# Expert rows gathered by sorted token number instead of scattered and reloaded, and sorted inside the first expert's loop

## The diff under test

- Attention also writes each finished tile of rows to DRAM (`x_rows`) on SyncE's queue, behind the loads of the same step, and waits for all 24 stores at its end. The token number is put into column 384 of each row at the start of attention.
- Routing no longer leaves each row's place: it turns places into the list of token rows in sorted order (`source`), and the gates into sorted order, with one-hot tiles and 24 + 24 small fp16 matmuls. Its GpSimd program issues the first 6 gathers before the block ends.
- The experts block gathers the sorted rows from `x_rows` with 24 indirect DMAs, tile by tile, with no scatter and no reload. Three tiles are gated, transposed and split before expert 0 starts; the other 21 are sorted inside its steps 0 to 6, three a step, and gated one step ahead.
- Expert 0 starts when its three pieces of `w1` are split. The other pieces of experts 0 and 1 are split two a step in its loop.
- The registers with each expert's first tail, number of tails and first column are loaded inside the loops instead of in front of them.

The core of the diff (GpSimd's and ScalarE's parts of the same steps are cut where they mirror what is shown):

```diff
+            def keep_rows(it):
+                sp.wait_ge(s_o, it.n + 1)
+                sp.dma_start(x_rows[P * it.n:P * it.n + P, :], xrows[:, it.n, :]).then_inc(s_kept, 16)
 
...
                 keys, nxt, rows_of = it.after(SQUARE + B), it.after(B), it.after(KQ)
+                if it.n == 0:
+                    sp.wait_ge(s_tok, 3)
                 if it.n >= 0 and nxt.exists():
                     sp.wait_ge(s_r, it.n + 1)
                     load_v(nxt)
...
                 if 2 * B <= keys.n < NT:
                     sp.wait_ge(s_ksq, keys.n - B + 1)
                     load_norm_keys(keys)
+                if it.n >= 0:
+                    keep_rows(it)
 
             each_item(-SQUARE, body)
+            sp.wait_ge(s_kept, 16 * NT)
 
...
+MID = NTOK // 2
+
+
+RING = 8
+AHEAD = 6
+
+
+def gather_tile(nc, pool, pers, x_rows, s_row, t):
+
+    need(pool, s_row[t % RING], 16 * (t // RING))
+    nc.gpsimd.indirect_dma_start(
+        out=pers["xrows"][:, t, :], out_offset=None,
+        in_=x_rows, in_offset=bass.IndirectOffsetOnAxis(ap=pers["source"][:, t:t + 1], axis=0)).then_inc(s_row[t % RING], 16)
+
+
...
+            def onto_tiles(of):
+                return of.unsqueeze(2).to_broadcast([P, NT, NT])
+
+            pool.wait_ge(s_at, 1)
+            nc.gpsimd.tensor_tensor(moved[:, :, 0], at_tile[:], onto_tiles(number[:]), ALU.mult).then_inc(s_mn, 1)
+            pool.wait_ge(s_g16, 2)
+            for a in range(2):
+                nc.gpsimd.tensor_tensor(moved[:, :, 1 + a], at_tile[:], onto_tiles(gate_16[:, a]),
+                                        ALU.mult).then_inc(s_mg, 1)
+            pool.wait_ge(s_src, 1)
+            for t in range(AHEAD):
+                gather_tile(nc, pool, pers, x_rows, s_row, t)
 
...
             pe.wait_ge(s_oh, 1)
...
+            pe.wait_ge(s_mn, 1)
+            for t in range(NT):
+                if t % LANES == 0:
+                    pe.wait_ge(s_al, t // LANES + 1)
+                last = nc.tensor.matmul(lt_bank[0][:, 0:NT], at_lane[:, t, :], moved[:, t, 0, :],
+                                        start=t == 0, stop=t == NT - 1)
+            last.then_inc(s_np, 1)
+            pe.wait_ge(s_mg, 2)
+            for t in range(NT):
+                last = nc.tensor.matmul(lt_bank[1][:, 0:2 * NT], at_lane[:, t, :],
+                                        moved[:, t, 1:3, :].rearrange("p a t -> p (a t)"), start=t == 0, stop=t == NT - 1)
+            last.then_inc(s_gp, 1)
 
...
+            link(nc.vector.tensor_copy(pos_i[:, 0], pos_f[:]))
+            nc.vector.tensor_scalar(pos_i[:, 2], pos_i[:, 0], 7, None, ALU.logical_shift_right).then_inc(s_pi, 1)
+            nc.vector.tensor_scalar(pos_i[:, 1], pos_i[:, 0], P - 1, None, ALU.bitwise_and).then_inc(s_pi, 1)
+            dve.wait_ge(s_pi, 2)
+            nc.vector.tensor_tensor(at_tile[:], lane[:, 0:NT].unsqueeze(1).to_broadcast([P, NT, NT]),
+                                    pos_i[:, 2].unsqueeze(2).to_broadcast([P, NT, NT]), ALU.is_equal).then_inc(s_at, 1)
+            for t in range(0, NT, LANES):
+                nc.vector.tensor_tensor(at_lane[:, t:t + LANES], lane[:].unsqueeze(1).to_broadcast([P, LANES, P]),
+                                        pos_i[:, 1, t:t + LANES].unsqueeze(2).to_broadcast([P, LANES, P]),
+                                        ALU.is_equal).then_inc(s_al, 1)
+            dve.wait_ge(s_g16, 1)
+            nc.vector.tensor_tensor(gate_16[:, 1], gate_u[:], gate_16[:, 0], ALU.subtract).then_inc(s_g16, 1)
+            dve.wait_ge(s_np, 1)
+            nc.vector.tensor_scalar(source[:], lt_bank[0][:, 0:NT], float(MID), None, ALU.add).then_inc(s_src, 1)
+
+            link(nc.vector.memset(start[:], 0.0))
+            dve.wait_ge(s_gp, 1)
+            link(nc.vector.tensor_copy(gate_u[:], lt_bank[1][:, 0:NT]))
+            nc.vector.tensor_tensor(gate[:], gate_u[:], lt_bank[1][:, NT:2 * NT], ALU.add)
+            link(nc.vector.tensor_copy(start[:, 1:E_N], incl[:, 0:E_N - 1, NT - 1]))
...
-        h_bank, y_bank, th_bank, ty_bank, sort_bank = bank[0:2], bank[2:5], bank[5:7], bank[7], bank[1:5]
+        h_bank, y_bank, th_bank, ty_bank, sort_bank = bank[0:2], bank[2:5], bank[5:7], bank[7], bank[5:8]
 
 
...
-        def shares(eng):
-
-            at = []
+        def gated_by_scalar(t):
+            return t % 3 == 2
+
+        def sorted_in_step(m):
+            first = FIRST + PER_STEP * m
+            return range(min(first, NT), min(first + PER_STEP, NT))
+
+        def pieces_in_step(m):
+
+            first = 3 + 2 * m
+            return [divmod(k, NPC) for k in range(first, min(first + 2, 2 * NPC))]
+
+        def share(eng, e, k):
+
+            if e == 0 and k != 1:
+                return 0
+            low, high = ((0, TAILS), (1, TAILS), (0, NTOK))[k]
+            return eng.value_load(tiles[0:1, e:e + 1, k], min_val=low, max_val=high)
+
+        def over_experts(eng, group, tail, soon):
+
+            at = [[None, None, None] for e in range(E_N)]
+            at[0] = [0, None, 0]
+
+            def shares_in_step(e, m):
+
+                if soon and e == 0:
+                    for k in range(3):
+                        if at[m][k] is None:
+                            at[m][k] = share(eng, m, k)
+                elif not soon and m in (2, 3):
+                    at[e][m - 2] = share(eng, e, m - 2)
+                elif not soon and m == 4 and e + 1 < E_N:
+                    at[e + 1][2] = share(eng, e + 1, 2)
+
             for e in range(E_N):
-                row = tiles[0:1, e:e + 1, :]
-                at.append((eng.value_load(row[:, :, 0], min_val=0, max_val=TAILS),
-                           eng.value_load(row[:, :, 1], min_val=1, max_val=TAILS),
-                           eng.value_load(row[:, :, 2], min_val=0, max_val=NTOK)))
-            return at
-
-        def over_experts(eng, at, group, tail):
-
-            for e, (first, count, col) in enumerate(at):
-                group(e, col)
+                group(e, at[e][2], shares_in_step)
+                first, count, col = at[e]
                 with eng.Fori(0, count) as i:
-                    tail(e, first + i, (col + i * TAIL + GROUP).with_bounds(min_val=GROUP, max_val=COLS - TAIL))
+                    tail(e, first + i if e else i, (col + i * TAIL + GROUP if e else i * TAIL + GROUP)
+                         .with_bounds(min_val=GROUP, max_val=COLS - TAIL))
 
         @block.sync
         def _(sp):
...
             for j in range(NPC):
                 stage_piece(0, j, j >= NSLOT)
-            sp.wait_ge(s_sc, 16 * NT)
-            for t in range(0, NT, LOADED):
-                sp.dma_start(xrows[:, t:t + LOADED, :], x_sorted[P * t:P * (t + LOADED), :]
-                             .rearrange("(t p) w -> p t w", p=P)).then_inc(s_row[t // LOADED], 16)
             for e in range(1, E_N):
                 for j in range(NPC):
                     stage_piece(e, j, True)
...
         @block.gpsimd
         def _(pool):
 
-            for t in range(NT):
-                pool.wait_ge(s_gated[t % 2], t // 2 + 1)
-                nc.gpsimd.indirect_dma_start(
-                    out=x_sorted, out_offset=bass.IndirectOffsetOnAxis(ap=place[:, t:t + 1], axis=0),
-                    in_=xrows[:, t, :], in_offset=None).then_inc(s_sc, 16)
+            for t in range(AHEAD, NT):
+                gather_tile(nc, pool, pers, x_rows, s_row, t)
             nc.gpsimd.memset(x_t[:, :, :, NTOK:COLS], 0.0).then_inc(s_pad, 1)
 
         @block.tensor
         def _(pe):
-            at = shares(pe)
-            for t in range(NT):
-                pe.wait_ge(s_row[t // LOADED], 16)
-                if t >= 4:
-                    pe.wait_ge(s_tl, t - 3)
+            def sort_tile(t):
+                pe.wait_ge(s_row[t % RING], 16 * (t // RING + 1))
+                if gated_by_scalar(t):
+                    pe.wait_ge(s_ga, t // 3 + 1)
+                else:
+                    pe.wait_ge(s_gd, t - t // 3 + (0 if t % 3 == 2 else 1))
+                need(pe, s_tl, t - 2)
                 for c in range(DC):
-                    last = nc.tensor.transpose(sort_bank[t % 4][:, P * c:P * c + P], xrows[:, t, P * c:P * c + P],
+                    last = nc.tensor.transpose(sort_bank[t % 3][:, P * c:P * c + P], xrows[:, t, P * c:P * c + P],
                                                ident[:])
                 last.then_inc(s_tp, 1)
-            pe.wait_ge(s_tl, NT)
-            pe.wait_ge(s_pad, 1)
-
-            def group(e, col):
+
+            for t in range(FIRST):
+                sort_tile(t)
+            pe.wait_ge(s_tl, FIRST)
+
+            def group(e, col, shares_in_step):
                 xs = [x_t[:, a, :, bass.ds(col, GROUP)] for a in range(2)]
                 par = e % 2
-                pe.wait_ge(s_lo, (e + 1) * NPC)
+                pe.wait_ge(s_lo, e * NPC + 3)
 
                 def hidden(m):
                     k = e * FC + m
...
                     if m == 0:
```

(132 more changed lines are left out.)

66 lines of the change are left out of this document (46 added, 20 removed).

## The computation

```python
# _attn_ref: B, H, S, D = 4, 8, 768, 48
for t in range(S):
    y[:, :, t] = np.einsum('bhd,bhde->bhe', q[:, :, t], state)
    v_old = np.einsum('bhde,bhd->bhe', state, kt)
    state = state + bt[:, :, :, None] * np.einsum('bhd,bhe->bhde', kt, vt - v_old)
# _moe_ref: x is (3072, 384), 8 experts, w1 (8, 384, 1024), w2 (8, 1024, 384)
logits = xn @ en.T / tau
expert_idx = np.argmax(logits, axis=1)
gate_w = probs[np.arange(N), expert_idx]
for e in range(E):
    mask = expert_idx == e
    h = np.maximum(x[mask] @ w1[e], 0.0)
    out[mask] = gate_w[mask, None] * (h @ w2[e])
# _moe2_ref: w_in (384, 2048), w_out (2048, 384), an ELU between the two products
```

## Baseline

| | before |
|---|---|
| median of 3 runs | 1010.33 us (1007.84 to 1013.25) |
| profiled execution, its own time | 1009.19 us |
| span in the profile | 1007.2 us |
| granted TensorE clock, mean | 0.963 |
| PE busy | 889.9 us (88%) |
| VectorE / ScalarE / GpSimd busy | 564.8 / 561.4 / 238.7 us |
| page, section 6: `v_in` load, 192 KB, issue to landing | 2.5 us |
| page, section 2, slices 14 and 15 of 40 (each 25.2 us): PE tenths | 2 and 0 |

### Its profile

The page is one execution under the profiler, slowest core; times in us unless marked ns, Lnnn a source line. Parts: engine busy times, 40 slices in busy tenths (PEclk is TensorE's granted clock), DMA queues, the critical chain, the costliest instruction groups (busy, mean ns, idle before and its releaser), DMA issues. The chain is left out here.

```text
span 1007.2 us, 27397 instructions
## 1 busy us (share of the span) xinstructions
PE 889.9 (88%) x11523; PEld 604.7 (60%) x11523; DVE 564.8 (56%) x998; ACT 561.4 (56%) x1045; POOL 238.7 (24%) x291
## 2 busy tenths in 40 slices
PE   3799898999979206999999999999999999999997
PEld 3688787888865104666666676555555555555553
DVE  7678787777645635666655632544444444444443
ACT  3677677777735425666666643545454454544543
POOL 5466666656541271000000000001001010010101
PEclk9899999999998657999999999999999999999999
DMA  8144333332100267554554400000000000000000
GB/s 309 55 124 128 114 110 121 111 103 72 42 2 2 90 242 265 158 157 141 154 154 142 136 1 2 1 1 32 1 1 33 1 31 0 0 31 0 32 1 31
DMA packets 38108, 78.80 MB, mean 78 GB/s; under 512 B 3816, under 2 KB 26480, under 8 KB 38000
## 3 DMA queue, kind: packets, MB, share of 16 engines
q1 hardware_dynamic: 34928, 67.77, 21.6%
q0 software_dynamic: 3072, 9.45, 2.5%
HBM read 67.76 MB, written 9.45 MB: 77 GB/s over the span
## 5 line engine op out<-in xcount | busy, mean ns | idle before, releaser
L1411 PE MATMUL bankH<-rows_or_y,wd 128*128 128x512 f16 (+1 forms) x864 | 201.7, 379 | 1.7 <-PEq L1050 1.7
L1423 PE MATMUL bankO<-wd,gd_hi 128*128 128x384 f16 x768 | 187.4, 326 | 1.3 <-DVE gd_lo L1500 0.7
L1411 PEld LDWEIGHTS bankH<-rows_or_y,wd 128*128 128x128 f16 x864 | 84.5, 98 | 93.7 <-issue 1.8
L1423 PE MATMUL bankO<-wd,gd_lo 128*128 128x384 f16 x384 | 125.2, 326 | 0.0
L656 DVE CAST_PREDICATED merge<-pair_mask,bankA 128x512 f16<-128x512 uint16 x120 | 85.2, 710 | 49.4 <-PE bankA L378 48.7
L1423 PEld LDWEIGHTS bankO<-wd,gd_hi 128*128 128x128 f16 x768 | 74.6, 98 | 62.7 <-DVE gd_lo L1500 3.5
L1527 POOL DMA_INDIRECT out<-o_rows,dest x24 | 25.7, 1069 | 343.3 <-ACT o_rows L1477 337.8
L1493 DVE SCALAR_TENSOR_TENSOR gd<-hd_exp,hd 128x512 f32<-128x512 f32 x96 | 66.4, 692 | 66.8 <-ACT hd_exp L1463 66.8
L1500 DVE SCALAR_TENSOR_TENSOR gd_lo<-gd,gd_hi 128x512 f16<-128x512 f32 x96 | 66.4, 692 | 64.4 <-ACT gd_hi L1471 64.4
L1471 ACT ACTIVATE gd_hi<-gd 128x512 f16<-128x512 f32 x96 | 60.4, 630 | 69.0 <-DVE gd L1493 69.0
L1461 ACT ACTIVATE hd<-bankH 128x512 f32<-128x512 f32 x96 | 57.2, 596 | 71.1 <-PE bankH L1411 71.0
(11 more groups left out here) (199 smaller groups left out, 1631.6 us busy)
## 6 DMA issues: line engine op xcount, KB each, us to landing
kq_t<-in_kq_rows SPq DMA_DIRECT2D x24, 512.0 KB, 4.4
stage<-in_moe_w SPq DMA_DIRECT2D x24, 512.0 KB, 3.7
stage<-in_moe_w SPq DMA_DIRECT2D x32, 384.0 KB, 3.8
k_tok<-in_k_pad SPq DMA_DIRECT2D x24, 384.0 KB, 3.5
rows_or_y<-x_sorted SPq DMA_DIRECT2D x12, 385.0 KB, 7.8
k_norm<-in_k_tok SPq DMA_DIRECT2D x24, 192.0 KB, 2.5
v_in<-in_v_tok SPq DMA_DIRECT2D x24, 192.0 KB, 2.5
stage<-in_moe_w_in SPq DMA_DIRECT2D x8, 384.0 KB, 3.5
```

The lines of the kernel that those rows point to most:

```text
L1411: last = nc.tensor.matmul(h_bank[f % 4][:, :], wd1[:, a, c, P * f:P * f + P], y_t[:, b, c, bass.ds(blk * NB, NB)], start=c == a == b == 0, ...
L1423: last = nc.tensor.matmul(o_bank[s][:, 0:DM], (g_lo if a else g_hi)[:, f % 4, P * s:P * s + P], wd2[:, b, f, :], start=f == a == b == 0, s ...
```

## Measured

The kernel needs nearly the same time, 0.32% less.

| | before | after |
|---|---|---|
| median of 20 runs | 1012.52 us | 1009.38 us |
| ratio, 95% interval | | 0.9968 (0.9955 to 0.9981) |
| profiled execution | 1009.19 us | 1012.65 us |
| span in the profile | 1007.2 us | 1010.9 us |

The change gains 0.3%, 3.2 us. The two profiled executions lie the other way round: executions of one kernel differ by 7 to 9 us here, so the traces are compared stage by stage, and totals by ratios, each against the kernel before timed beside it. Differences in us between two totals are worked out from the ratios. The median of before, 1010.33 us over the three runs that the forecast started from, is 1012.52 us over twenty.

The account below looks back on a forecast made before the run. The prediction took the kernel before to be bound by moving rows between attention and the first expert. With 30 us gained and 25 lost, 5 to 6 us faster, it forecast 1004.5 us, range 995 to 1016 us.

Parts of the forecast that it names:

- the last landing: Between attention and routing: the last row store must land before routing begins, adding 2.7 us.
- The new start of expert 0: From routing to the first expert: expert 0 starts near 369 us, 30 us sooner.
- The list of sorted rows: In routing: the permutation that sorts the rows adds about 4.7 us, so the first gather is issued near 348.5 us.
- 10 us for the gathers: At routing's end: six gathers, 1.10 us each plus 0.3 us of issue, and a slow first one, about 10 us.
- a slow first gather: At routing's end: the first of the six gathers takes 2 us more.
- The given-back time: In expert 0's loop: sorting tiles and splitting weights there makes it grow by 25 us, from 20.9 us.
- handoffs: In expert 0's loop: VectorE's work of about 4.9 us a step becomes some 5.5 us with waits between engines.
- The other side: In expert 0: gaps keep TensorE at half clock, about 7.7 us a step, kernel about 1018 us; slower at 0.17.

## Afterwards

### Why the prediction was right in direction and wrong in size

**Main cause.** The forecast was a gain of 5 to 6 us. The change gained 3.2 us and not more because storing the attention rows to DRAM while attention runs costs about 10 us there. Putting the stores alone into the kernel before made it slower by 1.21% (0.88 to 1.54), 1025.4 us; moving them from attention to routing's start gave 1000.5 us, ratio 0.9870 against 0.9968, which is 9.9 us faster than the changed kernel. So the rest of the change is worth about 13 us, and 13 less 10 is the 3.2 us measured.

**The failed step: the cost of the stores.** The forecast held that of the row stores only the last landing would count, 2.7 us. That term exists: 2.9 us more lie between attention's last row copy and routing than before. But attention itself became longer, which the forecast had at zero without a reason: by 12.8 us from the trace of before to that of the changed kernel, and by some 8 us from the mean of five traces without such stores to the mean of six with them. It is not the waits in SyncE's queue: put into the kernel before without the stores they gave a ratio of 1.0017 (0.9995 to 1.0039). It goes with the bytes, if less than in proportion: a quarter of each row stored there gave 1.0033, whole rows 1.0121, whole rows twice 1.0180. The time is seen in TensorE, which has no transfer of its own to wait for: it stops in the middle of rows of matmuls that need nothing new, 10.4 to 14.2 us in all where rows are stored and 4.6 to 7.1 us where they are not. In the changed kernel the longest pause is 2.2 us, and behind each of the three longest (1.9 to 2.2 us) the granted clock falls from 2.4 to 1.2 GHz and comes back within 4 us: one item (128 rows) with such a pause took 14.35 us at a mean clock of 0.88, the same item before 11.36 us at 1.00.

By their times these pauses are waits for instructions. Every pause over 0.5 us, 75 in nine traces, ends 1.2 to 1.6 us after a 16 KB instruction packet has been moved by the DMA engines. In 66 of them the DMA engines were more than half busy with data in the 2 us before that packet started. The packet before the 2.2 us pause started at 80.04 us, as a burst at a DMA share of 0.84 ended. That the stores hold the packets back is read from these times and from the pauses' growth with the stores; no run changed the order of packets alone. The Trainium skill ("DMA: Bandwidth & Descriptors", section "SWDGE vs HWDGE vs iDMA") says that each DMA engine takes turns between its queues. No run here shows such turns, and what keeps a packet waiting, the engines or something before them, stays open.

**The new start of expert 0, late by 4 us.** Forecast, 61 us after routing's begin; measured 65.3, against 94.2 before. The list of sorted rows was ready 42.7 us into routing where places had been ready at 35.8: 7.0 us, not 4.7. Then 2.0 us more passed, as GpSimd first multiplied the gates. The six gathers took 7.4 us, as most show 0.95 us and 0.30 between; 2.6 us went to the change of block, before the other engines began. The forecast's 10 us for the gathers came out by luck: it had 2 us for a slow first gather, which took 1.18 us, and nothing for the change of block. The Trainium skill ("Perfetto Trace Analysis", section "DMA Instruction — SWDGE (GPSIMD)") says the shown end of such an instruction is that of writing its descriptors, not of moving the data. The trace agrees: with three gathers ahead and `w1` loaded early, ScalarE waited 3.8 us, until 364.72 us, for rows whose gather is shown to end at 361.29 us on GpSimd's line.

**The given-back time, overestimated by 7 us.** The forecast gave expert 0's loop 46 us; it took 39.0, against 21.5. VectorE's part was rightly named as the pace, and its work rightly summed at 4.9 us a step, but a step took 4.7 us and not 5.5 (seven steps from 389.96 to 423.04 us): the 0.6 us of handoffs did not come. VectorE was busy all the time from 410 to 420 us, where its column, the third behind the length, shows 10.00:

```profile
410.00:420.00 10.00, 8.09 (x58) 5.60 (x57) 10.00 (x20) 9.05 (x20) 0.00 (x0) 1.00 0.56 174
```

**The other side, half clock in expert 0, did not come.** The forecast's way to a slower kernel was that gaps in every step keep TensorE at half clock. The clock averaged 0.94 of full over its loop: TensorE was busy for 32.5 of 39.0 us.

```profile
386.27:425.26 38.99, 32.48 (x217) 22.13 (x218) 33.76 (x61) 29.70 (x60) 13.48 (x12) 0.94 0.74 229
```

**What the stage's parts are worth.** With all tiles sorted ahead of expert 0 the changed kernel took 1020.6 us, 11 us more; with the 22 register loads of each engine ahead of it 1019.1 us, 10 us more. The loads held TensorE for some 14.6 us, 0.7 us each. In the loop, where the changed kernel makes the same loads, TensorE's idle time put down to "issue" is only 2.9 us in all, so nearly all of their cost is hidden. The forecast did not price these two moves by themselves.

**Luck.** The forecast missed the start of expert 0 by 4 us one way and its loop by 7 us the other, and these two partly cancel. From routing's begin to expert 0's end it had some 8 us of gain; the traces have 11.5, and the ratios some 13 for all but the stores. So outside attention the sum came out near for partly wrong reasons, and what brought the total below the forecast were the stores. Of the 4.9 us between 1004.5 us forecast and 1009.38 us measured, 2.2 us are that the kernel before took 1012.52 us over twenty runs and not 1010.33.

### What to carry to other kernels

A transfer that nothing waits for can still cost: with TensorE busy with many short matmuls, move bulk stores to a stretch where the DMA engines are idle, and judge them by TensorE's "issue" pauses. Here 4.7 MB moved from attention into routing were free, and with three gathers ahead instead of six and the first weights loaded in routing gave 991.6 us, ratio 0.9782 (0.9750 to 0.9814). Load registers where an engine has slack, since 22 in a row cost some 15 us on TensorE. Compare stages over several traces: with the same code the end of attention varied by 6.5 us.

### What was unexpected in the hardware

Row stores of 18 GB/s (4.7 MB over 260 us), on top of some 90 GB/s of loads, lengthened TensorE's pauses for "issue" in attention from 4.6 to 12.6 us, at DMA engines busy for 0.36 of the time. Each such pause over 0.5 us, 75 in nine traces, ended 1.2 to 1.6 us after the end of a 16 KB instruction packet. One register load takes about 0.7 us on TensorE (14.6 us for 22). The change from routing to experts took 2.6 us after GpSimd's last gather, and 0.5 us before the change, when GpSimd had been idle.
